# Attention with a chunked state: one multiply-and-add per head for the state update, and another order on TensorE

## Chip, cores, metric

One Trainium2 chip, one NeuronCore of it. The metric is the device time of one execution in microseconds (us).

## What is computed

The reference is a chain of three layers. This case touches only the first, an attention-like recurrence over S = 768 positions for B = 4 batches and H = 8 heads of D = 48, with a complex decay per position:

```python
def _attn_ref(q, k, v, a_re, a_im):
    mag = np.sqrt(a_re * a_re + a_im * a_im)
    scale = np.minimum(mag, 0.999) / (mag + 1e-06)
    a_re_n, a_im_n = (a_re * scale, a_im * scale)
    for t in range(S):
        ar, ai = (a_re_n[:, :, t, :, None], a_im_n[:, :, t, :, None])
        new_re = ar * S_re - ai * S_im
        new_im = ar * S_im + ai * S_re
        kv = np.einsum('bhd,bhe->bhde', k[:, :, t], v[:, :, t])
        S_re, S_im = (new_re + kv, new_im)
        y[:, :, t] = np.einsum('bhd,bhde->bhe', q[:, :, t], S_re)
```

Its rows then go through a layer of 8 experts (each row to the expert of its largest logit) and through a maxout layer of three products and an output product. All is float32.

## The kernel before

The program has three blocks one behind the other: `attention` (L101), `experts` (L907) and `last_layer`. Each engine runs a list of instructions of its own; the order on an engine is that of the code, and engines wait for each other on counting semaphores. A block begins when the one before it has ended on all engines.

**Tiling of attention.** The 768 positions are 6 tiles of 128 (`TILES`), the 32 heads of all batches 8 groups of 4 (`GROUPS`, `GH`). A tile and a group make one of 48 steps; n is the step's number, g its group. In a tile the positions are 4 chunks of 32 (`CHUNKS`). The complex state is carried as 96 rows (real and imaginary part of 48) per head. The decays become phases and logarithms, whose running sums over positions TensorE makes as products with triangular matrices; ScalarE turns them into `grow`, `fade`, `tail`, `fac` and the sines and cosines `trig`.

**What a group passes through.** GpSimd makes `qe` and `qn` (q times `grow`, rotated by `trig`), VectorE makes `ke` and `kn` (L584, L593) and `k3n`, the keys with `tail` (L601), each a step ahead. TensorE transposes `qn` and `kn` (`turned`, L781), ScalarE copies the results to `QT` and `KT` (L407, L412). `score` (L793) multiplies keys by queries within chunks, VectorE masks the scores into `SM` in two operations (`masks`, L621 and L625). One step later `key_values` (L807) multiplies keys by values, for each chunk, into two PSUM banks `KV`. VectorE then carries the state over the four chunks, below. `values` (L820, L825) adds queries times chunk states `M` and masked scores times values, and ScalarE copies the rows out (L423).

**The state over the chunks, on VectorE.** `first_state` (L640) writes `M` of chunk 0 from `state` and a factor. For each chunk j, `kept` (L645) multiplies `M[j]` of all four heads by the factors of that step, which it reads from `fac` spread over 48 columns, into `T`; `added` (L652, L654) adds the products from PSUM and writes `M[j + 1]`, or `state` after the last chunk:

```python
nc.vector.tensor_tensor(T[:, j % 2], M[:, g % 2, j], carried(g, CHUNKS + 1 + j), ALU.mult).then_inc(s["t_ok"], 1)
...
nc.vector.tensor_tensor(M[:, g % 2, j + 1], T[:, j % 2], new, ALU.add).then_inc(s["m_ok"], 1)
```

**Work for later heads between them.** In odd steps TensorE runs `near` (L762) and `phases` (L754 to L756) for a coming batch of two groups, and `onward` (L766), the tail sum, at the very end of the step; it waits until ScalarE has written `fade` (L389). In even steps it runs `factors` (L771), and `logits` (L843); `gate_rows` (L836) is in odd steps. ScalarE's part is `decays` (L387, L389) in odd steps and `tail` (L395), `whole` (L366), `fac` (L400), `trig` (L374 to L377) in even ones. The next half tile's decays are prepared in stages of one step each: stage 0 `flips` (L539) and squares, stage 1 `square_sum` (L518), `mag` (L340), `denominator` (L528) and `cap` (L533), stage 2 three logarithms and `turn` (L347 to L355), then `exact_den` (L544, L547) and `tangent` (L552), stage 3 `log_ratio` (L557), `log_decay` (L563), arctangent `ratio` (L359) and `signed` (L568). So four steps make one round of this work, and a tile holds two.

**The order on the engines.** It is written out by hand in one `step` function per engine: VectorE's at L656, TensorE's at L846, ScalarE's at L429. TensorE's step n is: transposes of q and k; in odd steps `gate_rows` and `near`; `score`; `values`; `phases` or `factors`; `logits`; `key_values` for group n - 1, which waits for VectorE's `state` of the step (L803), as it writes the `KV` banks that `added` reads; `onward`. VectorE's step has the pieces of the chain (`kept`, `added`) alternate with other work, and both masks in front of the last `added`. SP issues all loads of q, k, v and of the decays for the next tiles.

## Time and profile before

| | |
|---|---|
| median of 3 runs | 1109.41 us (1108.03 to 1109.7) |
| profiled execution, its own time | 1109.09 us |
| its span, first to last instruction | 1107.3 us |
| mean granted TensorE clock | 0.921 |
| TensorE busy, products | 1005.5 us (91%) |
| TensorE busy, weight loads | 865.6 us (78%) |
| VectorE busy | 650.0 us (59%) |
| ScalarE busy | 546.9 us (49%) |
| GpSimd busy | 209.7 us (19%) |
| last `added` of attention starts | 455.97 us |

The busy shares are means over the whole program. Attention takes the time up to about 460 us; behind it TensorE is busy nearly all the time. In the trace's lines an entry is line, engine, operation, output<-inputs; a number in brackets is the idle time of the engine just before the instruction and who ended it. PE is TensorE, PEld its weight loads, DVE VectorE, ACT ScalarE, POOL GpSimd.

### The profile page before, as it was taken

To read this page: it belongs to the slowest core of one execution; us is meant where nothing else is said; L and a number is where in the kernel's file an instruction comes from. 1 tells how busy PE (TensorE), PEld (TensorE's weight loads), DVE (VectorE), ACT (ScalarE), POOL (GpSimd) and SP (SyncE) were. 2 spreads that over 40 slices of the span, in tenths; PEclk is the share of its full clock that TensorE was granted. 3 is DMA by queue.
4 is the path that set the end of the run, shared out by engine and by line. 5 is a ranking of instruction groups with operands and counts; after the bars stand their busy time and mean duration, and the time that the engine had idled before them with its cause. 6 is when DMAs were issued, how large, how long until landed. Compare 5 with 4: busy or idle time off the path is not lost. (4 is left out here: it accounts for less than half of the span.)

```text
span 1107.3 us, 27373 instructions
## 1 busy us (share of the span) xinstructions
PE 1005.5 (91%) x10480; PEld 865.6 (78%) x10481; DVE 650.0 (59%) x1373; ACT 546.9 (49%) x899; POOL 209.7 (19%) x193
## 2 busy tenths in 40 slices
PE   5878788788888788889999999999899999999997
PEld 3456666666666667679999999999788888888986
DVE  5578888889888888656555655556731212121210
ACT  7678767777777765225544555444622122122211
POOL 2222212131322212051011110000022122222222
PEclk9678877888878878799999999999999999999999
DMA  9423433333442311382332233030000000000000
GB/s 182 83 50 69 102 73 82 80 73 84 85 87 52 73 28 43 121 309 63 128 135 82 75 128 121 1 115 0 1 1 29 1 29 1 29 12 18 22 8 29
DMA packets 172050, 74.86 MB, mean 68 GB/s; under 512 B 152864, under 2 KB 165280, under 8 KB 171936
## 3 DMA queue, kind: packets, MB, share of 16 engines
q1 hardware_dynamic: 165408, 59.15, 21.3%
q0 software_dynamic: 3072, 9.44, 2.5%
q10 hardware_dynamic: 3456, 4.72, 1.2%
q8 instruction: 75, 1.23, 0.5%
q14 instruction: 39, 0.32, 0.1%
HBM read 63.86 MB, written 9.44 MB: 66 GB/s over the span
## 5 line engine op out<-in xcount | busy, mean ns | idle before, releaser
L1203 PE MATMUL B<-xT,W 128*128 x1488 | 171.4, 275 | 2.5 <-issue 2.4
L1203 PEld LDWEIGHTS B<-xT,W 128*128 128x128 f32 x1488 | 169.1, 192 | 3.0 <-issue 3.0
L1125 DVE TENSOR_TENSOR W2l<-W,W2h 128x768 fp32r<-128x768 f32 x124 | 113.2, 955 | 36.6 <-ACT W2h L1025 36.0
L1393 PE MATMUL L<-zT,high 128*128 128x512 f32 x324 | 126.2, 389 | 2.6 <-DVE low L1349 2.6
L1393 PE MATMUL L<-zT,low 128*128 128x512 f32 x324 | 126.2, 390 | 0.0
L1393 PE MATMUL L<-zT_low,high 128*128 128x512 f32 x324 | 126.2, 389 | 0.0
L1025 ACT ACTIVATE W2h<-W 128x768 fp32r x124 | 104.4, 847 | 34.0 <-PE B L1221 31.6
L303 POOL TENSOR_TENSOR qn<-qe,trig 128x384 f32<-128x384 f32 x48 | 62.0, 1291 | 244.1 <-ACT trig L377 239.8
L1301 POOL TENSOR_TENSOR h_low<-h_full,hz 128x512 fp32r<-128x512 f32 x36 | 46.4, 1290 | 312.6 <-ACT hz L1334 312.6
L1366 DVE TENSOR_TENSOR m<-L,m 128x512 f32<-128x512 f32 x36 | 24.9, 692 | 129.8 <-PE L L1393 128.5
L1334 ACT ACTIVATE hz<-h_full 128x512 fp32r<-128x512 f32 x36 | 22.8, 632 | 148.1 <-DVE h_full L1372 148.1
L1013 ACT ACTIVATE hid_h<-B 128x512 fp32r<-128x512 f32 x62 | 37.0, 598 | 111.6 <-PE B L1203 111.6
L1117 DVE SCALAR_TENSOR_TENSOR hid_l<-B,hid_h 128x512 fp32r<-128x512 f32 x62 | 42.8, 692 | 83.2 <-ACT hid_h L1013 83.2
L645 DVE TENSOR_TENSOR T<-M,fac 96x192 f32<-96x192 f32 x192 | 90.1, 469 | 2.4
L1221 PE MATMUL B<-W2h,hid_h 128*128 128x384 f32 x248 | 85.8, 346 | 0.1
L807 PE MATMUL KV<-vblk,k3n 64*96 64x96 f32 x768 | 55.3, 294 | 31.7 <-DVE state L654 31.7
L1221 PE MATMUL B<-W2l,hid_h 128*128 128x384 f32 x248 | 83.6, 337 | 0.0
L807 PEld LDWEIGHTS KV<-vblk,k3n 64*96 64x96 f32 x768 | 47.2, 197 | 46.6 <-issue 46.5
L1221 PE MATMUL B<-W2h,hid_l 128*128 128x384 f32 x248 | 83.4, 336 | 0.0
L1393 PEld LDWEIGHTS L<-zT,high 128*128 128x128 f32 x324 | 60.8, 188 | 15.2 <-issue 2.8
L1393 PEld LDWEIGHTS L<-zT,low 128*128 128x128 f32 x324 | 60.8, 188 | 12.7
L1393 PEld LDWEIGHTS L<-zT_low,high 128*128 128x128 f32 x324 | 60.8, 188 | 12.5
(178 smaller groups left out, 2023.9 us busy)
## 6 DMA issues: line engine op xcount, KB each, us to landing
W<-in_moe_w SPq DMA_DIRECT2D x16, 1536.0 KB, 9.4
are<-in_a_re SPq DMA_DIRECT2D x12, 384.0 KB, 4.0
aim<-in_a_im SPq DMA_DIRECT2D x12, 384.0 KB, 5.3
qin<-in_q SPq DMA_DIRECT2D x24, 192.0 KB, 3.2
kin<-in_k SPq DMA_DIRECT2D x24, 192.0 KB, 3.5
vin<-in_v SPq DMA_DIRECT2D x24, 192.0 KB, 3.2
vblk<-in_v SPq DMA_DIRECT2D x96, 48.0 KB, 2.4
attention_rows<-ysb ACTq DMA_DIRECT2D x24, 192.0 KB, 3.1
```

The source lines that it names most:

```text
L303: nc.gpsimd.tensor_tensor(qn[:, p], x, trig[:, h:h + GH], ALU.mult).then_inc(s["q_nat"], 1)
L645: nc.vector.tensor_tensor(T[:, j % 2], M[:, g % 2, j], carried(g, CHUNKS + 1 + j), ALU.mult).then_inc(s["t_ok"], 1)
L807: ins = nc.tensor.matmul(KV[a][0:C2, h * 2 * D:(h + 1) * 2 * D], k3n[at, p, h].rearrange("p c d -> p (c d)"), vblk[at, gg * GH + h].rearra ...
L1013: nc.scalar.activation(hid_h[:, p, half * 512:(half + 1) * 512], banks[2 * p + half][:], ACT.Relu).then_inc(s["hid_high_ok"], 1)
L1025: nc.scalar.activation(W2h[:, g], w2raw[:, bass.ds(base + g * GC, GC)], ACT.Copy).then_inc(s["w2_high_ok"], 1)
L1117: nc.vector.scalar_tensor_tensor(out=hid_l[:, p, at], in0=banks[2 * p + half][:], scalar=0.0, in1=hid_h[:, p, at], op0=ALU.max, op1=ALU.su ...
L1125: nc.vector.tensor_tensor(W2l[:, g], w2raw[:, bass.ds(base + g * GC, GC)], W2h[:, g], ALU.subtract).then_inc(s["w2_low_ok"], 1)
L1203: ins = nc.tensor.matmul(banks[2 * p + half][:, j % 4 * P:(j % 4 + 1) * P], W1[:, w, c * FF + j * P:c * FF + (j + 1) * P], xf[:, bass.ds(x ...
L1221: ins = nc.tensor.matmul(banks[4 + p][:, 0:DM], h_[:, p, j * P:(j + 1) * P], w_[:, g, at:at + DM], start=(j == 0 and k == 0), stop=(j == K ...
L1301: nc.gpsimd.tensor_tensor(h_low[:, j], h_full[:, u % 2], hz[:, j], ALU.subtract).then_inc(s["h_low"], 1)
L1366: nc.vector.tensor_tensor(m2[:], banks[1 + 3 * (u % 2)][:], m1[:], ALU.max).then_inc(s["m2_ok"], 1)
L1393: ins = nc.tensor.matmul(out_, stationary(a_, c), moving(b_, c), start=(c == 0 and k == 0), stop=(c == count - 1 and k == 2))
```

## The change

The scratch tile `T` and its semaphore go. For each chunk, `added` is now four operations, one per head, each with the head's factor as a per-partition scalar read from `fac`: `M[j] * factor + KV`, written to `M[j + 1]` or `state`. `kept` goes. On VectorE `rotated`, `square_sum` and `log_ratio` stand ahead of the first `added`; `log_decay` and `flips` stand between chunks; `masks` is split into `own_mask`, ahead of the last `added`, and `over_mask`, behind it. On TensorE `key_values` of the group and `onward` of the batch leave the end of the step and stand in the next step, behind its transposes, `onward` first.

```diff
--- before.py
+++ after.py
@@ -134,7 +134,6 @@
         KT = sb("KT", [C2, 2, GW])
         SM = sb("SM", [P, 4, GH, CHUNK])
         M = sb("M", [C2, 2, CHUNKS, GH, D])
-        T = sb("T", [C2, 2, GH, D])
         state = sb("state", [C2, BH, D])
         ysb = sb("ysb", [P, 2, DM])
         xT = sb("xT", [P, 2, DM])
@@ -147,7 +146,7 @@
         names = ("cst_in tables_in a_in0 a_in1 q_in0 q_in1 q_in2 q_in3 v_in0 v_in1 v_in2 v_in3 zeroed squared summed mag_ok abs_re_ok den_ok rden_ok "
                  "den_log seed_ok logs_ok miss_den capped_ok ratio_ok angle_ok diff_ok lm_ok flip_ok turn_ok phi_sum "
                  "whole_ok phase_ok abs_ok trig_ok near_ok e_ok next_ok tail_ok f_ok fac_ok qe_ok ke_ok q_nat k_nat k3_nat "
-                 "q_turned k_turned q_ev k_ev q2b_ok scored masked kv_ok m_ok t_ok s_ok y_ok y_out "
+                 "q_turned k_turned q_ev k_ev q2b_ok scored masked kv_ok m_ok s_ok y_ok y_out "
                  "xt_ok xt_out lg_ok lg_out y_st0 y_st1 tri_ok self_squared").split()
         s = {n: sem(n) for n in names}
         a_in = [s["a_in0"], s["a_in1"]]
@@ -609,7 +608,7 @@
                 e = fac[:, h:h + GH, 0:CHUNKS].unsqueeze(3).broadcast_to([C2, GH, CHUNKS, HALF])
                 nc.vector.tensor_tensor(x[:, :, :, HALF:2 * HALF], x[:, :, :, 2 * HALF:3 * HALF], e, ALU.mult).then_inc(s["q2b_ok"], 1)
 
-            def masks(i, g):
+            def own_mask(i, g):
 
                 sm = SM[:, (g - 1) % 4]
                 wait(dve, s["scored"], G(1, i, g))
@@ -619,6 +618,12 @@
                 nc.vector.memset(mark[:], 0.0)
                 m = own.unsqueeze(1).broadcast_to([P, GH, 2, HALF])
                 nc.vector.copy_predicated(dst, m.bitcast(I32), src[:, :, 0::2]).then_inc(s["masked"], 1)
+
+            def over_mask(i, g):
+
+                sm = SM[:, (g - 1) % 4]
+                src = SC[:, 0:GH * 3 * HALF].rearrange("s (h x i) -> s h x i", h=GH, i=HALF)
+                dst = sm.rearrange("s h (x i) -> s h x i", i=HALF)
                 wait(dve, s["masked"], G(2, i, g, -1))
                 nc.vector.memset(mark[:], 0.0)
                 m = over.unsqueeze(1).broadcast_to([P, GH, HALF])
@@ -639,19 +644,17 @@
                 wait(dve, s["y_ok"], G(1, i, g, -3))
                 nc.vector.tensor_tensor(M[:, g % 2, 0], group_state(g), carried(g, CHUNKS), ALU.mult).then_inc(s["m_ok"], 1)
 
-            def kept(i, g, j):
+            def added(i, g, j):
+
+                h0 = (g - 2) % GROUPS * GH
                 wait(dve, s["m_ok"], G(4, i, g, -8 + j + 1))
-                wait(dve, s["s_ok"], G(1, i, g, -2))
-                nc.vector.tensor_tensor(T[:, j % 2], M[:, g % 2, j], carried(g, CHUNKS + 1 + j), ALU.mult).then_inc(s["t_ok"], 1)
-
-            def added(i, g, j):
-                wait(dve, s["t_ok"], G(4, i, g, -8 + j + 1))
                 wait(dve, s["kv_ok"], G(1, i, g, -1))
                 new = KV[j // 2][0:C2, 0:GH * 2 * D].rearrange("c (h a d) -> c h a d", a=2, d=D)[:, :, j % 2]
-                if j + 1 < CHUNKS:
-                    nc.vector.tensor_tensor(M[:, g % 2, j + 1], T[:, j % 2], new, ALU.add).then_inc(s["m_ok"], 1)
-                else:
-                    nc.vector.tensor_tensor(group_state(g), T[:, j % 2], new, ALU.add).then_inc(s["s_ok"], 1)
+                for h in range(GH):
+                    dst = M[:, g % 2, j + 1, h, :] if j + 1 < CHUNKS else state[:, h0 + h, :]
+                    ins = nc.vector.scalar_tensor_tensor(out=dst, in0=M[:, g % 2, j, h, :], scalar=fac[:, h0 + h, CHUNKS + 1 + j:CHUNKS + 2 + j],
+                                                         in1=new[:, h], op0=ALU.mult, op1=ALU.add)
+                ins.then_inc(s["m_ok"] if j + 1 < CHUNKS else s["s_ok"], 1)
 
             def step(i, g, static, more):
 
@@ -666,38 +669,32 @@
                     first_state(i, g)
                 if ahead:
                     faded(*following)
-                if chain:
-                    kept(i, g, 0)
-                if prep:
-                    carried_keys(i, g)
-                if chain:
-                    added(i, g, 0)
                 if ahead:
                     rotated(*following)
-                if chain:
-                    kept(i, g, 1)
                 if stage == 1:
                     square_sum(*hf[:2])
                 if stage == 3:
                     log_ratio(*hf[:2])
                 if chain:
+                    added(i, g, 0)
+                if prep:
+                    carried_keys(i, g)
+                if chain:
                     added(i, g, 1)
                 if batch:
                     reduced(*batch)
-                if chain:
-                    kept(i, g, 2)
                 if stage == 3:
                     log_decay(*hf[:2])
-                if chain:
-                    added(i, g, 2)
                 if stage == 0:
                     flips(*hf[:2])
                 if chain:
-                    kept(i, g, 3)
+                    added(i, g, 2)
                 if live:
-                    masks(i, g)
+                    own_mask(i, g)
                 if chain:
                     added(i, g, 3)
+                if live:
+                    over_mask(i, g)
                 if prep:
                     across(i, g)
                 if stage == 1:
@@ -848,11 +845,17 @@
                 prep, live = n < NG, n >= 1 and n - 1 < NG
                 batch = batch_at(i, g, more) if prep else None
                 odd = g % 2 == 1
+                before = (i, g - 1) if g else (i - 1, GROUPS - 1)
+                made = batch_at(*before, more or not g) if not odd and (not static or 0 < n <= NG) else None
                 if prep:
                     turned(i, g, "q")
                     turned(i, g, "k")
                 if static and n == 0:
                     onward(0, 1)
+                if made:
+                    onward(*made)
+                if n >= 2 and n - 2 < NG:
+                    key_values(*before)
                 rows = odd and n >= 5 and (n - 5) // 2 < NT
                 if rows:
                     gate_rows(i, g)
@@ -870,10 +873,6 @@
                     factors(*batch)
                 if not odd and n >= 6 and (n - 6) // 2 < NT:
                     logits(i, g)
-                if live:
-                    key_values(i, g)
-                if batch and odd:
-                    onward(*batch)
 
             def fill(count):
                 for _ in range(count):
```

## Rows read from the trace of the kernel before

**Rows 1.** Busy time in 50 us: PE, PEld, DVE, ACT, POOL; clock, DMA.

```profile
250.00:300.00 50.00, 41.16 (x795) 32.00 (x795) 44.15 (x114) 36.37 (x65) 12.36 (x12) 0.80 0.45 93
```

**Rows 2.** Waits from 60 to 440 us: us in total, times, longest.

```profile
ACT QT L407 <- PE TQ L781: 55.1, 34, 2.8
...
DVE ratio L544 <- ACT turn L355: 11.4, 10, 1.9
...
DVE ratio L528 <- ACT mag L340: 11.1, 10, 1.5
...
DVE k3n L601 <- PE KV L807: 4.2, 4, 1.7
```

**Rows 3.** VectorE in order of time, one period: start, duration, instruction.

```profile
258.18 1.13 DVE L568 SCALAR_TENSOR_TENSOR turn<-flip,ratio 128x768 f32<-128x768 f32 x1 [0.80 <-ACT ratio L359]
...
265.48 0.34 DVE L654 TENSOR_TENSOR state<-T,KV 96x192 f32<-96x192 f32 x1
...
273.89 0.96 DVE L528 TENSOR_TENSOR ratio<-turn,mag 128x768 f32<-128x768 f32 x1 [1.07 <-ACT mag L340]
...
282.88 0.96 DVE L544 SCALAR_TENSOR_TENSOR ratio<-ratio,turn 128x768 f32<-128x768 f32 x1 [1.90 <-ACT turn L355]
...
289.45 0.54 DVE L576 SCALAR_TENSOR_TENSOR phase<-whole,PH 128x384 f32<-128x384 f32 x1
...
293.66 1.13 DVE L568 SCALAR_TENSOR_TENSOR turn<-flip,ratio 128x768 f32<-128x768 f32 x1 [0.81 <-ACT ratio L359]
```

**Rows 4.** TensorE in order of time, same period.

```profile
257.19 1.60 PE L807 MATMUL KV<-vblk,k3n 64*96 64x96 f32 x16 [1.71 <-DVE state L654]
...
260.46 0.84 PE L836 MATMUL PH<-mats,ysb 128*128 128x128 f32 x3
...
265.96 0.92 PE L807 MATMUL KV<-vblk,k3n 64*96 64x96 f32 x16
...
268.53 0.55 PE L793 MATMUL SC<-QT,KT 96*32 96x48 f32 x32
...
269.82 1.53 PE L771 MATMUL LX<-mats,lm 128*96 128x9 f32 x16
```

**Rows 5.** ScalarE in order of time, same period.

```profile
268.20 0.59 ACT L407 ACTIVATE QT<-TQ 96x512 f32<-96x512 f32 x1 [1.77 <-PE TQ L781]
...
271.38 0.23 ACT L400 ACTIVATE fac<-LX 96x72 f32<-96x72 f32 x1 [1.04 <-PE LX L771]
...
280.24 0.83 ACT L349 ACTIVATE capped<-capped 128x768 f32<-128x768 f32 x1
...
280.98 0.92 ACT L350 ACTIVATE mag<-mag,soft 128x768 f32<-128x768 f32 x1
...
281.80 0.31 ACT L423 ACTIVATE ysb<-Y 128x192 f32<-128x192 f32 x1
...
282.01 0.83 ACT L355 ACTIVATE turn<-turn 128x768 f32<-128x768 f32 x1
```

**Rows 6.** Short VectorE operations behind attention: two of the timeline, one group by shape.

```profile
465.96 0.87 DVE L1072 TENSOR_TENSOR_SCAN cum<-cmat,B 128x24 f32<-128x24 f32 x8 [0.32 <-PE B L1159]
...
467.07 0.17 DVE L1075 TENSOR_TENSOR offs<-off,cum 128x8 f32<-128x8 f32 x1
...
L1132 DVE SCALAR_TENSOR_TENSOR wm<-saux,v_exp 128x1 f32 x31 | 6.6, 214 | 0.0
```

**Rows 7.** T products and adds: min/median/max ns, mean, two in time.

```profile
L645 DVE TENSOR_TENSOR T<-M,fac x192: 340/353/1167, 53.1 to 455.6; 96x192 f32<-96x192 f32 x192
L652 DVE TENSOR_TENSOR M<-T,KV x144: 337/345/351, 54.3 to 455.2; 96x192 f32<-96x192 f32 x144
...
L645 DVE TENSOR_TENSOR T<-M,fac 96x192 f32<-96x192 f32 x192 | 90.1, 469 | 2.4
...
262.44 0.34 DVE L645 TENSOR_TENSOR T<-M,fac 96x192 f32<-96x192 f32 x1
...
262.82 0.35 DVE L652 TENSOR_TENSOR M<-T,KV 96x192 f32<-96x192 f32 x1
```

## The prediction

> **What bounds the kernel now.** I read the windows first [rows 1]: in a stretch of 50 us in the middle of attention VectorE is busy for 44.15 us, TensorE for 41.16 at a granted clock of 0.80, ScalarE for 36.37. So VectorE is nearest to being the bound, but not alone. Then who waits for whom, from 60 to 440 us [rows 2]: VectorE's idle time is short waits for ScalarE, `ratio` (L544) for `turn` 11.4 us and `ratio` (L528) for `mag` 11.1 us, ten times each, and 4.2 us of `k3n` for the key-value products. ScalarE in turn waits 55.1 us for the q transposes. Then the order of time [rows 3]. The pattern repeats every four steps: VectorE's `turn` (L568) starts at 258.18 and again at 293.66, 35.48 us apart; by the ten waits each of [rows 2] the stage holds ten such periods. Inside this one stand waits of 1.07 for `mag`, 1.90 for `turn` and 0.81 for `ratio`.
>
> From 258.18 the chain that sets the pace is this. TensorE's products of the step wait until 257.19 for `state`; the transposes stand behind them and are done at 260.46, 3.27 us later, all at the lower of the two clock levels (products of 1.60 us against 0.92 at 265.96) [rows 4]; 3.27 - 1.60 leaves 1.7 for the transposes. From there TensorE has no gap up to the factors at 269.82. ScalarE's QT copy waits 1.77 us for the transposes, `fac` starts at 271.38 and waits 1.04 [rows 5], `mag` ends at 273.86, just before L528 at 273.89. From then on ScalarE works without a pause until `turn` (L355) ends at 282.84, 8.98 us later, and L544 starts at 282.88. From L544 to the next L568 it takes 10.78 us: VectorE's own work up to `phase` (289.45, ends 289.99), then 3.67 us of ScalarE (sines and arctangent).
>
> **Part 1: one multiply-and-add per head.** Per step four T products and four adds of 192 elements go, and 16 operations of 48 elements come. An operation's end overlaps the next by about 0.08 us: eight scans take 0.87 us in all, 0.10 each, while an 8-element subtraction lasts 0.17 [rows 6]. So an old one costs 0.35 - 0.08 = 0.27, or 0.38 where it waits for the one right in front of it (262.44 to 262.82) [rows 7]. Per step that is 8 x 0.27 and two to four times 0.11, 2.4 to 2.6 us, without disturbances.
>
> The new operation isn't in the trace. Forty-eight elements without a pointer: 0.17 + 40/960 = 0.21. A pointer scalar: the 1-element operation with one lasts 0.214, against 0.17 for 8 elements without, so +0.05. That is 0.26 long. What it costs in a row depends on whether the pointer's part overlaps: 0.13 if it is hidden wholly, 0.27 if pointer operations don't overlap at all. ScalarE shows the middle case: `mag` (L350), with a pointer bias, lasts 0.92 against 0.83 of L349 and still gives way 0.10 before its end (280.98 to 281.80) [rows 5]. I take **0.185** per operation, 0.74 per chunk, 2.96 per step: 0.3 to 0.5 more than the undisturbed old ones. A wait of 0.11 between chunks stays only where nothing is put between them, once in a period.
>
> Disturbances: T lasts 353 ns in the median and up to 1167, mean 469; the adds, which read PSUM, never exceed 351 [rows 7]. The long ones lie beside GpSimd. So T loses 0.12 x 192 = 22 us over the stage, and the new operations have the adds' operands (one SBUF tensor, one PSUM tensor). The Trainium skill (SBUF — State Buffer, "SBUF: two separate sides") states that a DVE operation with two SBUF inputs and a GpSimd operation lock each other out; the trace agrees, 351 against 1167 ns. I book little of the 22 us: in the step after L568 the three GpSimd products follow each other, and when T is gone `kn` meets the third. There I move 0.8 us from T to `kn`, and drop the 0.4 us of the last T.
>
> A rule speaks against this part. The Trainium skill (Perfetto Trace Analysis, "Optimizing Scalar/DVE Operations") puts about 60 ns on a DVE operation on SBUF, about 125 on PSUM, and advises larger operations; as an estimate by that page 16 small ones would cost 2.8 us and the eight old ones 2.3. The trace doesn't show the PSUM surcharge (345 against 353 ns), but the direction is that of my own sum.
>
> **Part 2: masks.** The second mask no longer stands right behind the first, whose end it waits for: 0.12 less, and its 0.13 comes behind `state`. Both help `state` to end earlier.
>
> **Part 3: `rotated` and the logarithms' difference ahead, all of a chunk in one place.** In the step with `phase` (289.45) two whole chunks now stand before it, 1.48, where T, M, T, M stood, 1.06. That is on the path: L544 to L568 grows by **0.42**, to 11.20. Behind `phase` nothing shows, since L568 waits for ScalarE.
>
> **Part 4: transposes ahead of the products.** The 16 products and the eight transposes stay, and no DMA moves; SP's waits on `q_nat`, `k_nat`, `y_ok` are far ahead. At 257.19 TensorE had been idle 1.71 us; the transposes (1.7) fit there, since their inputs are there (GpSimd and VectorE made them a step before). The products then start about when they did, and all behind them is 1.6 us earlier; the QT copy too, as ScalarE is free when it has released L568 at 258.18. At 265.96 the phases end, now 264.3; the next transposes follow at once instead of behind products and tail sum, so QT comes 3 us earlier than 268.20. The products of that step now wait behind transposes and tail sum for `state`. What is late next: VectorE's own chain. After L568 (1.06): `M` 0.66, `ke` 0.27, `kn` 1.27, four chunks 2.96, `k3n` 0.47, `flip` 0.47, first mask 0.21, and 0.08 to the end: `state` ends at 7.45 (before: 265.82 - 258.18 = 7.64). Then products and scores follow: +0.1, +0.86, scores to factors 1.29 (268.53 to 269.82), factors to `fac` 1.56, to the end of `mag` 2.48: **13.74**, against 15.68. Plus ScalarE's 8.98: L544 at 22.75, against 24.70. VectorE alone would be there at about 22.1, so it is ScalarE that ends this wait.
>
> **Sum.** Period: 22.75 + 11.20 = 33.95, 1.5 less; ten of them: 15 us. In the last tile the waits of `k3n` for products shrink by some 3 us, while its light steps and the two after them give back 1; in the first tile 0.5 us: in all **-17.5**. The profiled execution took 1109.09 us (span 1107.3), the median is 1109.41, 0.3 above: 1109.4 - 17.5 = **1092**. What follows attention starts behind it and is only shifted.
>
> **Rivals.** A period holds 24 new operations on the path (8 before `phase`, 16 before `state`), the last tile some 130 more: 370 x (price - 0.185).
> *Pointer hidden*, 0.13: 20 us less, 1072. For it: the old operations overlap by 0.08 at any length. Against: ScalarE's row, where the pointer comes on top.
> *Pointer operations don't overlap*, 0.27: 31 us more, 1123, **slower**. The place is VectorE between `kn` and `state`; it decides from 0.185 + 17.5/370 = 0.23 on. For it: twice the number of instructions, and no two such operations in a row in this trace. Against: the scans at 0.10, and ScalarE's overlap. The Trainium skill (VectorE: DVE Perf Modes, "Rules for kernel authors") says of chained DVE operations not to fuse for speed and to keep their count small; here the count doubles, and the trace leaves this open.
> *Products late*: they now stand behind transposes and tail sum, and the latter waits for `fade`. If VectorE then waits for the products in the even steps, the 1.95 us per period is lost and only 0.42 stays: 1109 + 4 = 1113; half of it lost: 1103. Against: between `state` and the first chunk stand 1.5 us of other work at least, 2.3 and more in the steps of a period, and the products take 0.92 to 1.6. It can bite in the last tile, where `k3n` already waits.
>
> **Chances.** Forecast 0.50, its own range 1083 to 1101 (a price of 0.16 to 0.21). Hidden pointer 0.20. No overlap 0.14. Products late 0.16, half of it above 1105. A measurement of this kernel tells 0.2%, 2.2 us, from no change. Faster: 0.50 + 0.20 + half of the last = 0.78; within it 0.06; slower 0.16. The range takes the hidden pointer's end and most of the late products: 1072 to 1112; beyond it are the dearer pointer operations.
>
> **What would show it.** Right: 16 operations of 0.25 to 0.28 us in each step, 0.18 to 0.19 apart, none much longer; QT's wait for the transposes, 55.1 us, below 20; the wait of L528 gone or under 0.3; that of L544 still there, ended by ScalarE; that of L568 about 0.8 or more; periods of 33.9 us. Wrong: a distance above 0.23 or below 0.15; waits of the first chunk for the products in the periods; the new operations stretched beside GpSimd; a clock below the 0.80 of before in the periods.

## The result, and the profile after

The changed kernel takes 1101.34 us in the median of five executions (1098.83 to 1104.51) against 1109.41 (1107.62 to 1110.06) before: ratio 0.9931, 95% interval 0.9905 to 0.9958. A second series on another occasion, run c0_change_again below, gave 0.9954 [0.9935, 0.9974]. So it is faster, by 5 to 8 us where 17.5 were forecast: right in direction, less than half in size. The profiled execution took 1099.45 us, 9.64 less than that of before (1109.09). From the starts of `state` and of `turn` these 9.64 us split like this: the ten periods 9.63 less, the stretch from the last L567 to the last `state` 1.99 less, the start of attention up to the second L567 1.26 more, everything behind the last `state` 0.8 more.

Line numbers are one to three lower than before: L568 is now L567, L544 is L543, L528 is L527; the transposes are L778, the products L804, the row transposes (`gate_rows`) L833, the logits L840. The multiply-and-add is L655.

The span is 1097.7 us. From the page of the changed kernel, the group of the new operation (busy, mean ns; idle before it); then its tile view (duration min/median/max in ns):

```profile
L655 DVE SCALAR_TENSOR_TENSOR M<-M,fac,KV 96x48 f32<-96x48 f32 x576 | 112.2, 253 | 6.6 <-PE KV L804 5.8
```

```profile
L655 DVE SCALAR_TENSOR_TENSOR M<-M,fac,KV x576: 247/253/263, 55.9 to 445.3; 96x48 f32<-96x48 f32 x192
```

The operation lasts 0.253 us and none takes more than 0.263 (into `state`, 0.260). The waits from 60 to 440 us, to be read against [rows 2] (us in total, times, longest):

```profile
PE PH L840 <- DVE phase L575: 27.2, 17, 2.5
...
ACT xT L442 <- PE PH L833: 11.4, 15, 2.1
...
DVE ratio L543 <- ACT turn L354: 11.1, 9, 1.5
...
DVE M L655 <- PE KV L804: 4.4, 4, 2.2
DVE ratio L527 <- ACT mag L339: 3.5, 3, 2.4
...
ACT QT L406 <- PE TQ L778: 2.3, 5, 0.9
```

QT's wait is down from 55.1 to 2.3 us, that of L527 from 11.1 to 3.5, and L543's stays. New is ScalarE's wait for the row transposes, 11.4 us in 15 places, and TensorE's wait for `phase` ahead of the logits has 27.2 us in 17 places, where before it had 16.0 in 9. Here is one ordinary period on VectorE, the counterpart of [rows 3]:

```profile
184.06 1.12 DVE L567 SCALAR_TENSOR_TENSOR turn<-flip,ratio 128x768 f32<-128x768 f32 x1 [0.71 <-ACT ratio L358]
...
187.32 0.77 DVE L655 SCALAR_TENSOR_TENSOR M<-M,fac,KV 96x48 f32<-96x48 f32 x4
...
196.02 0.54 DVE L575 SCALAR_TENSOR_TENSOR phase<-whole,PH 128x384 f32<-128x384 f32 x1
...
198.57 0.95 DVE L527 TENSOR_TENSOR ratio<-turn,mag 128x768 f32<-128x768 f32 x1
...
207.49 0.96 DVE L543 SCALAR_TENSOR_TENSOR ratio<-ratio,turn 128x768 f32<-128x768 f32 x1 [1.14 <-ACT turn L354]
...
218.79 1.13 DVE L567 SCALAR_TENSOR_TENSOR turn<-flip,ratio 128x768 f32<-128x768 f32 x1 [0.71 <-ACT ratio L358]
```

L567 to L567 is 34.73 us. L527 waits for nothing any more; L543 starts 23.43 after L567, and from there to the next L567 it takes 11.30. Four multiply-and-adds start and are done in 0.77, with the next operation 0.70 behind their start: (0.70 + 0.08 - 0.253) / 3 = 0.176 from one to the next. TensorE [rows 4] and ScalarE [rows 5] in the middle of the same period:

```profile
193.99 1.53 PE L768 MATMUL LX<-mats,lm 128*96 128x9 f32 x16
196.71 1.44 PE L840 MATMUL PH<-wg,xT 128*128 128x16 f32 x6 [1.19 <-DVE phase L575]
197.98 1.07 PE L778 MATMUL TQ<-mats,qn 128*96 128x128 f32 x4
198.84 1.06 PE L778 MATMUL TK<-mats,kn 128*96 128x128 f32 x4
199.84 1.60 PE L804 MATMUL KV<-vblk,k3n 64*96 64x96 f32 x16
201.37 0.90 PE L833 MATMUL PH<-mats,ysb 128*128 128x128 f32 x3
```

```profile
195.55 0.23 ACT L399 ACTIVATE fac<-LX 96x72 f32<-96x72 f32 x1 [1.09 <-PE LX L768]
...
197.09 0.94 ACT L339 ACTIVATE mag<-seed,tiny 128x768 f32<-128x768 f32 x1
...
202.30 0.49 ACT L442 ACTIVATE xT<-PH 128x384 f32<-128x384 f32 x1 [0.48 <-PE PH L833]
...
206.63 0.83 ACT L354 ACTIVATE turn<-turn 128x768 f32<-128x768 f32 x1
```

`mag` ends 13.97 us after L567. From there to the end of `turn` it is 9.43 us, not the 8.98 of before: xT waits 0.48 for the row transposes in the middle of ScalarE's run. These stand behind a TensorE that waited 1.19 for `phase` and then did transposes and products slowly. The windows around it (same columns as [rows 1]) show the clock:

```profile
190.00:195.50 5.50, 5.09 (x138) 4.21 (x135) 5.41 (x25) 3.26 (x8) 0.00 (x0) 1.00 0.06 11
198.00:201.30 3.30, 3.30 (x25) 2.77 (x25) 3.21 (x9) 3.27 (x8) 0.44 (x1) 0.50 0.85 169
```

At 2.4 GHz (1.00) before the wait, at 1.2 GHz (0.50) behind it. The period at 253.16 is the counter-example: there the same group of transposes takes 0.62 and 0.60 and the products 0.92, xT doesn't wait, `mag` to `turn` is 8.82, and the period is 33.78 us. TensorE waited 1.19 for `phase` there too, so that wait doesn't always cost the clock.

The product groups in the step ahead of `mag` depend on the clock in the same way. TensorE in the period at 253.16 and in the one at 358.29:

```profile
260.60 0.92 PE L804 MATMUL KV<-vblk,k3n 64*96 64x96 f32 x16 [0.79 <-DVE state L655]
...
362.33 0.86 PE L822 MATMUL Y<-vin,SM 32*32 32x48 f32 x32
...
366.68 0.92 PE L804 MATMUL KV<-vblk,k3n 64*96 64x96 f32 x16
```

In the first the products wait 0.79 for `state` and start 7.44 after L567. In the second TensorE comes out of slow groups (values 0.86, at the higher clock 0.54) and has no gap: the products start at 8.39, though `state` had ended at 7.28.

**Ten periods**, before: 33.93, 35.31, 35.32, 35.59, 35.31, 35.31, 35.48, 35.48, 36.93, 35.32. After: 31.06, 34.36, 34.54, 35.43, 34.73, 34.37, 33.78, 34.37, 36.98, 34.73. Seven are 0.6 to 1.7 shorter, the first 2.9, and two, the 35.43 and the 36.98, gain next to nothing. These two hold, ahead of `mag`, a pause of TensorE in the middle of a group of equal products (in order of time; the last line is VectorE's):

```profile
158.73 0.76 PE L768 MATMUL LX<-mats,lm 128*96 128x9 f32 x7
160.45 0.93 PE L768 MATMUL LX<-mats,lm 128*96 128x9 f32 x9 [0.96 <-issue]
...
330.42 0.54 PE L822 MATMUL Y<-vin,SM 32*32 32x48 f32 x30
332.47 0.33 PE L822 MATMUL Y<-vin,SM 32*32 32x48 f32 x2 [1.51 <-issue]
332.73 2.73 PE L768 MATMUL LX<-mats,lm 128*96 128x9 f32 x16
```

```profile
338.00 0.96 DVE L527 TENSOR_TENSOR ratio<-turn,mag 128x768 f32<-128x768 f32 x1 [2.44 <-ACT mag L339]
```

No semaphore releases the second part of the group ("issue"); what does is found in the last experiment. Behind the 1.51 the factors take 2.73 instead of 1.53 (the lower clock again), and L527, which elsewhere waits 0.70 at most, waits 2.44. A third pause, of 1.41 us, lies in the period at 218.79, far behind `mag`, in the factors of the other even step. That period is an ordinary one (34.37), so this pause costs nothing:

```profile
245.63 0.34 PE L768 MATMUL LX<-mats,lm 128*96 128x9 f32 x2
247.38 1.27 PE L768 MATMUL LX<-mats,lm 128*96 128x9 f32 x14 [1.41 <-issue]
```

### The profile page after: what moved, and what is told of

Same layout as the page of the kernel before. It is cut to its first block and busy times, and to the rows that moved or that the text cites. A ratio compares the mean times of both kernels' runs of the same rounds, so it can differ in the third digit from the quotient of the medians.

```text
span 1097.7 us, 27569 instructions
## 1 busy us (share of the span) xinstructions
PE 1001.9 (91%) x10480; PEld 860.7 (78%) x10481; DVE 657.1 (60%) x1757; ACT 546.5 (50%) x899; POOL 204.7 (19%) x193
## 5 line engine op out<-in xcount | busy, mean ns | idle before, releaser
L1024 ACT ACTIVATE W2h<-W 128x768 fp32r x124 | 104.5, 847 | 33.9 <-PE B L1220 31.5
L655 DVE SCALAR_TENSOR_TENSOR M<-M,fac,KV 96x48 f32<-96x48 f32 x576 | 112.2, 253 | 6.6 <-PE KV L804 5.8
L302 POOL TENSOR_TENSOR qn<-qe,trig 128x384 f32<-128x384 f32 x48 | 55.3, 1151 | 243.2 <-ACT trig L376 240.0
L804 PEld LDWEIGHTS KV<-vblk,k3n 64*96 64x96 f32 x768 | 49.3, 208 | 34.3 <-issue 34.3
L804 PE MATMUL KV<-vblk,k3n 64*96 64x96 f32 x768 | 58.3, 307 | 14.5 <-DVE state L655 14.5
```

The source lines that it names most:

```text
L302: nc.gpsimd.tensor_tensor(qn[:, p], x, trig[:, h:h + GH], ALU.mult).then_inc(s["q_nat"], 1)
L655: ins = nc.vector.scalar_tensor_tensor(out=dst, in0=M[:, g % 2, j, h, :], scalar=fac[:, h0 + h, CHUNKS + 1 + j:CHUNKS + 2 + j], in1=new[:, ...
L804: ins = nc.tensor.matmul(KV[a][0:C2, h * 2 * D:(h + 1) * 2 * D], k3n[at, p, h].rearrange("p c d -> p (c d)"), vblk[at, gg * GH + h].rearra ...
L1024: nc.scalar.activation(W2h[:, g], w2raw[:, bass.ds(base + g * GC, GC)], ACT.Copy).then_inc(s["w2_high_ok"], 1)
```

## The experiments

Theory A, mine, in the expectations: the gain comes from TensorE's order, and the multiply-and-add is a wash. Edits are against the changed kernel. Each ratio is to the kernel before in the same series.

**TensorE's order as before, VectorE's part of the change.** (It keeps the split masks and the new places of `rotated`.)

```diff
-                if made:
-                    onward(*made)
-                if n >= 2 and n - 2 < NG:
-                    key_values(*before)
...
+                if live:
+                    key_values(i, g)
+                if batch and odd:
+                    onward(*batch)
```

> VectorE's part of the change alone (one multiply-and-add per head, its order, split masks), TensorE in the order of before. Theory A (most of the gain is TensorE's order): the ScalarE waits of VectorE for mag and turn stay at about 11 us each, and two whole chunks ahead of phase cost 0.4 us per period, so periods of 35.3 to 35.8 us and 1106 to 1113 us. Rival B (the multiply-and-add itself brings it, by the disturbances of T that go): periods of 34.4 to 34.8 us and at most 1102 us.

1112.31 us, ratio 1.003 [1.0007, 1.0053]. The waits, 60 to 440 us:

```profile
ACT QT L406 <- PE TQ L778: 50.6, 32, 2.9
...
DVE ratio L543 <- ACT turn L354: 13.6, 10, 1.5
DVE ratio L527 <- ACT mag L339: 10.9, 10, 1.4
```

The old waits are all back, and the periods, 35.49 in the mean, are those of before (35.40). VectorE's part alone brings nothing or costs 0.3%.

**TensorE's order of the change, VectorE as before**, with `T`, `kept` and both masks together:

```diff
+            def kept(i, g, j):
...
+                nc.vector.tensor_tensor(T[:, j % 2], M[:, g % 2, j], carried(g, CHUNKS + 1 + j), ALU.mult).then_inc(s["t_ok"], 1)
```

> TensorE's part alone (key-value products and tail sum behind the next step's transposes), VectorE with T, eight operations a step and the order of before. Theory A: the wait for the q transposes shrinks from 55 to under 5 us, mag ends 13.8 to 14.1 us after L568, L544 to L568 stays at 10.8, periods of 34.0 to 34.3 us: 1095 to 1099 us, faster than the full change by 0.2% to 0.5%. Rival B: within 2 us of the kernel before. A third case: the first chunk's add waits for the products, as T stands between state and it only, and gives back half: 1102.

1100.13 us, ratio 0.992 [0.9888, 0.9953]: the whole gain, though a little above the 1095 to 1099 expected. Periods 34.00 in the mean, 33.6 to 34.3 where no pause falls, so 0.4 shorter than the change's own; the last tile takes 57.5 us from L568 to `state` instead of the change's 52.6 (56.5 in c0_change_again). `k3n`, early in the old order, waits 15.1 us for the late products:

```profile
DVE k3n L601 <- PE KV L807: 15.1, 12, 3.1
```

**Two operations per chunk in the change's own order**, T product and add for all four heads, the add behind its product:

```diff
-                for h in range(GH):
...
+                nc.vector.tensor_tensor(T[:, j % 2], M[:, g % 2, j], carried(g, CHUNKS + 1 + j), ALU.mult).then_inc(s["t_ok"], 1)
+                wait(dve, s["t_ok"], G(4, i, g, -8 + j + 1))
...
+                nc.vector.tensor_tensor(dst, T[:, j % 2], new, ALU.add).then_inc(s["m_ok"] if j + 1 < CHUNKS else s["s_ok"], 1)
```

> The full change in all its orders, but each chunk again as T = M * factor and T + KV, two operations for four heads. Per chunk 0.27 + 0.385 = 0.655 us against 0.70. Theory A (the multiply-and-add by itself brings nothing): within 3 us of the full change, T mean again near 0.45 us beside GpSimd. Rival B (the multiply-and-add helps, as T collides with GpSimd): 5 us or more slower than the full change.

1102.9 us, ratio 0.9952 [0.9931, 0.9972], the change's own; periods 34.33 in the mean against 34.39 of c0_change_again. This mean is made of two differences that cancel: the first period is 34.40 instead of 31.06, the nine others are some 0.4 shorter. `T` is stretched beside GpSimd as ever:

```profile
L654 DVE TENSOR_TENSOR T<-M,fac x192: 342/347/1162, 56.9 to 447.3; 96x192 f32<-96x192 f32 x192
```

With the three runs A is shown for the time as a whole: TensorE's order brings the gain, and one multiply-and-add per head is worth what two operations for four heads are.

**A constant instead of the pointer.** It leaves out the decay of the state between chunks (all factors 0.9).

```diff
-                    ins = nc.vector.scalar_tensor_tensor(out=dst, in0=M[:, g % 2, j, h, :], scalar=fac[:, h0 + h, CHUNKS + 1 + j:CHUNKS + 2 + j],
+                    ins = nc.vector.scalar_tensor_tensor(out=dst, in0=M[:, g % 2, j, h, :], scalar=0.9,
```

> The full change, with the constant 0.9 in place of the factor read from fac: this leaves out the decay between chunks. It prices the pointer: without it an operation lasts 0.20 instead of 0.253 us and starts 0.125 us after the one before instead of 0.176. Then 24 operations of a period are 1.2 us shorter; if they are on the path as forecast, periods of 33.2 us and 12 to 16 us less in all. If ScalarE's and TensorE's chains bound the periods: 3 to 6 us less.

1089.03 us, ratio 0.9825 [0.9802, 0.9847], 14 us below the change in the same series.

```profile
L655 DVE SCALAR_TENSOR_TENSOR M<-M,KV x576: 183/191/201, 55.0 to 436.3; 96x48 f32<-96x48 f32 x192
```

The pointer costs 0.062 us in each operation (253 - 191), and none of it overlaps: the operation behind four of them starts 0.45 us after the first, with the pointer 0.70. The time is in the range expected, but not for the reason expected, which was periods of 33.2 us: they are 33.92 in the mean, as VectorE now waits in them for ScalarE at all three places, 49 us in all. The profiled executions lie 9.3 us apart (1091.45 and 1100.77). Of these 4.6 are in the periods and 5.5 in the last tile, 51.0 us against 56.5, with 0.8 lost elsewhere; and that tile differs by as much between other versions.

**Where do the missing 0.45 us of a period like the one at 218.79 go?** Claim: `phase` stands behind two whole chunks, TensorE waits for it ahead of the logits, and all behind them, down to the row transposes, is late for xT. Three edits, `reduced` one chunk earlier, the logits behind the next step's transposes, and both:

```diff
-                if chain:
-                    added(i, g, 1)
                 if batch:
                     reduced(*batch)
+                if chain:
+                    added(i, g, 1)
```

```diff
+                if odd and n >= 7 and (n - 7) // 2 < NT:
+                    logits(i, g - 1)
...
-                if not odd and n >= 6 and (n - 6) // 2 < NT:
+                if n == NG + 4:
                     logits(i, g)
```

> The full change, with phase ahead of the second chunk on VectorE. If the stretch from L544's successor through phase to the next turn (ratio, arctangent) is on the path as forecast: 0.70 us less per period (the second chunk's four operations at 0.175), 34.4 to 33.7 us, 6 to 7 us less in all than the full change. If VectorE's total work is the bound: no change, within 1.5 us.

> The full change, with the gate logits behind the next step's transposes. Theory A (the missing 0.45 us of a period: TensorE stands idle for phase in front of the logits, so the transposes and products behind them come later and at the lower clock, then the row transposes, then ScalarE's xT): the wait of xT falls from 11.4 to under 5 us, mag to turn 8.9 instead of 9.4, periods of 33.9 to 34.0: 4 us less than the full change. Rival C (only phase being late matters): no change, within 1.5 us.

> The full change with both edits: phase ahead of the second chunk, logits behind the next step's transposes. If the missing part of the periods is TensorE idle for phase: no period above 34.1 us except where TensorE pauses inside a group; common period 33.5 to 33.9, ratio to the kernel before 0.989 to 0.993. If the two edits act on the same wait: no better than either alone, common period 33.9.

The change itself ran again beside the version with the logits late:

> The changed kernel itself, as the measure for the three others on this chip. Ratio to the kernel before between 0.990 and 0.996; periods of 34.4 us with one or two longer by 1 to 2.6 us where TensorE pauses inside a group of products.

| | us | ratio | common period | `mag` to `turn` | mean period | last tile |
|---|---|---|---|---|---|---|
| the change again | 1103.1 | 0.9954 [0.9935, 0.9974] | 34.36 | 9.42 | 34.39 | 56.5 |
| `phase` early | 1101.58 | 0.9932 [0.9907, 0.9958] | 33.7 to 34.2 | 8.98 | 33.84 | 56.6 |
| logits late | 1099.48 | 0.9934 [0.9909, 0.9959] | 33.9 to 34.7 | 8.98 | 34.42 | 54.0 |
| both | 1097.98 | 0.991 [0.9874, 0.9946] | 33.7 to 34.2 | 8.98 | 33.85 | 55.5 |

ScalarE with `phase` early, around the place where xT waited:

```profile
198.68 0.49 ACT L442 ACTIVATE xT<-PH 128x384 f32<-128x384 f32 x1
```

There the wait is gone and 8.98 back in each of the three: this part is shown. (In total xT waits 16.8 us with `phase` early, 6.2 with the logits late; most of it now lies 1.4 to 1.8 us behind L567, outside the stretch from `mag` to `turn`.) `phase` early was to shorten L543 to L567 by 0.70 as well and did so by 0.19, to 11.11: L567 no longer waits for ScalarE, so VectorE's own work ends last there. What is left is TensorE: with `phase` early `state` ends at 7.10, but the products start at 7.38 to 7.93, most of them without a gap in front, as at 248.88:

```profile
255.79 0.81 PE L763 MATMUL LX<-lm,mats 128*128 128x384 f32 x2
256.53 0.92 PE L804 MATMUL KV<-vblk,k3n 64*96 64x96 f32 x16
```

In the total the gain is hard to find, and both expectations on the time missed in part. With the logits late two periods are 33.91 and 33.93, as forecast, four are 34.2 to 34.7, and three hold pauses (35.47, 36.25, 36.10). Their mean, 34.42, is the change's, so that the median is 3.6 us lower, near the 4 expected, is luck; the last tile is 2.5 shorter. With `phase` early the periods are 5.5 us shorter in sum (ten times 34.39 - 33.84), but the median is only 1.5 lower. The version with both, whose common periods were expected at 33.5 to 33.9, is the lowest of all that compute everything; its interval overlaps that of the change.

**Row transposes ahead of the products**, so that xT can't wait for them:

```diff
                     onward(*made)
-                if n >= 2 and n - 2 < NG:
-                    key_values(*before)
                 rows = odd and n >= 5 and (n - 5) // 2 < NT
                 if rows:
                     gate_rows(i, g)
+                if n >= 2 and n - 2 < NG:
+                    key_values(*before)
```

> The full change, with the row transposes (gate_rows) ahead of the key-value products in odd steps. Theory A (what was missing is ScalarE's xT, which waits for the row transposes that now stand behind the products): the wait of xT, 11.4 us from 60 to 440 us, falls below 3; from the end of mag to the end of turn 8.8 to 8.9 us instead of 9.4; periods of 33.9 us instead of 34.4: 4 to 5 us less than the full change. Rival C (the path is longer through TensorE's lower clock as such, wherever the rows stand): mag to turn stays at 9.4 and the time within 1.5 us.

1123.69 us, ratio 1.0127 [1.0095, 1.0158], a miss: no gain but 20 us lost. TensorE, then ScalarE:

```profile
209.29 0.87 PE L833 MATMUL PH<-mats,ysb 128*128 128x128 f32 x3 [2.79 <-issue]
```

```profile
209.03 0.16 ACT L472 ACTIVATE lg<-PH 128x16 f32<-128x16 f32 x1
```

The row transposes write the bank out of which ScalarE first has to copy the logits (`lg`, at the end of its sines). The trace calls the wait "issue", but it ends 0.1 us behind `lg`. In the change the products fill it; here they queue behind it, and `added` waits 27.7 us for them. The order of the change, products first, is thus better than it looks from xT alone.

**Products ahead of the tail sum**, on top of both edits above:

```diff
-                if made:
-                    onward(*made)
...
                     key_values(*before)
+                if made:
+                    onward(*made)
```

> As the kernel with phase early and logits late, and with the key-value products ahead of the tail sum in even steps. In the last tile VectorE waits 0.9 to 2.2 us at a time for these products behind transposes and tail sum; 0.75 us less in each of three or four such steps: 2 to 3 us less than that kernel, periods unchanged. Rival: ScalarE's tail comes 0.9 us later in each even step, and fac with it: mag later, periods up to 0.5 us longer, no gain.

1101.87 us, ratio 0.994 [0.9917, 0.9964]; `mag` 14.3 to 14.7 after L567 instead of 13.6 to 14.1, common periods 34.4 to 34.7, half a microsecond longer, as its rival case had it. `added` waited only 6.6 us for products and now waits 3.4, which is too little to pay for it.

**What are the pauses?** In the change's trace the three above follow TensorE's product number 1831, 3196 and 4562, some 1365 apart (the expectations count some products twice and give numbers 21 to 38 higher): a matter of the place in the program (P), or of these groups (Q)? The 16 products that fill the start became four narrow ones each (each counts twice in the records, so 96 more there):

```diff
-                for _ in range(count):
-                    nc.tensor.matmul(Y[:, 0:3 * P], mats[:, C_TRI, :], mats[:, C_ID:C_ID + 3, :].rearrange("p c d -> p (c d)"), start=True, stop=True)
+                for _ in range(count * 4):
+                    nc.tensor.matmul(Y[:, 0:96], mats[:, C_TRI, :], mats[:, C_ID, 0:96], start=True, stop=True)
```

> The full change, with each of the 16 fill products at the start as four of a quarter of the width, 48 products more ahead of everything else. Theory P (TensorE's pauses of 1 to 2 us belong to a place in its list of instructions, every 1375 products or so, as when new instructions are brought in): they come at the same count from the start, near 1853, 3230, 4603, thus 48 products earlier in the work, in another group of the step. Rival Q (they belong to a time, or to a group of products): they stay in the factors at 158 and 245 us and in the values at 331 us, at counts 48 higher. The time moves by up to 4 us either way, as the pauses then hit other places.

1100.72 us, ratio 0.9932 [0.9907, 0.9956]. Within the ten periods pauses stand behind product 3572, 4937 and 5185: neither at the old numbers nor at the old places of the work. Then the DMA queues gave the hint. This is the change in the microsecond from 158 on:

```profile
q8 instruction: 1, 0.02, 5.8%
```

It is one packet, 16 KB of instructions, 5.8% of 16 engines' microsecond long, 0.93 us; it ends at 158.9, and TensorE goes on at 160.45. Held against all pauses of over 0.3 us within scores, values and factors, 49 in the 13 traces to then, before's included, each ends 1.21 to 1.59 us behind the end of such a packet, while the packets come some 7 us apart. So there was a theory to test: TensorE waits for its own instructions. One packet's worth more of filling products, 128 by the records, should bring the pauses back to the change's groups:

```diff
-                for _ in range(count):
...
+                for _ in range(count * 5):
+                    nc.tensor.matmul(Y[:, 0:96], mats[:, C_TRI, :], mats[:, C_ID, 0:96], start=True, stop=True)
```

> TensorE's pauses again, the change with more filling products at the start. New theory (I): TensorE waits for its own instructions. In the traces so far the 49 pauses of over 0.3 us within a group of like products end 1.21 to 1.59 us behind the end of a 16 KB instruction packet of DMA queue 8, and such packets come one per 136.5 recorded products of attention on average. Each of the 16 filling products is now five of quarter width; one counts as two in the records, so 128 records come on top, which hold two instructions each and no waits. If 16 KB are those 256 instructions, all the work behind is shifted by exactly one packet, and it meets the packets' ends where the change did: pauses at the change's counts (1852, 3227, 4600) plus 128, about 1980, 3355, 4728, within 15, in the same groups (the factors, the factors, the masked scores' products), in the fourth and the ninth of the ten periods. Shifted by 96 records before (0.7 of a packet) they lay elsewhere (3610, 5000, 5248). Every pause again ends 1.2 to 1.6 us behind the end of a packet. Time: the change's, 1101 to 1104 us, perhaps 1 to 5 us later for the longer start. Rival (II): pauses have another cause (transfers of the inputs, chance); then they need not come back to those groups, and those that come stand at no fixed distance to the instruction packets.

```profile
165.05 0.76 PE L768 MATMUL LX<-mats,lm 128*96 128x9 f32 x7
166.99 0.93 PE L768 MATMUL LX<-mats,lm 128*96 128x9 f32 x9 [1.18 <-issue]
...
336.72 0.54 PE L822 MATMUL Y<-vin,SM 32*32 32x48 f32 x30
338.86 0.35 PE L822 MATMUL Y<-vin,SM 32*32 32x48 f32 x2 [1.60 <-issue]
```

To the product the same places as in the change: seven factors, pause, nine; 30 values, pause, two. The third (253.27) is in the factors as well, all in the periods forecast, and the periods (34.28, 34.38, 35.68, 34.70, 34.03, 34.36, 33.76, 37.25, 34.71 from the second on) repeat those of the change within 0.6 us, one by one. Each ends 1.30 to 1.49 us behind a packet. And the counts are 1959, 3324 and 4690, each 128 above the change's 1831, 3196 and 4562. A pause in the first period comes back too (465 in the change, 593 here). TensorE's records from the start to the middle pause, the change, then this version (PE's count is the first in brackets):

```profile
0.00:245.90 245.90, 197.84 (x3196) 143.94 (x3198) 206.80 (x660) 184.39 (x307) 59.02 (x65) 0.82 0.45 89
```

```profile
0.00:251.80 251.80, 201.27 (x3324) 153.47 (x3326) 206.82 (x660) 183.94 (x307) 59.33 (x65) 0.85 0.43 87
```

The time, 1110.77 us, ratio 1.0036 [1.0017, 1.0054], is beyond what was expected: attention begins 6.5 us later (second L567 at 55.19), and what stands behind it takes 655.9 instead of 652.1; why the latter grows is open. So the cause of the pauses is shown: TensorE reaches the end of a block of instructions before the next has been loaded. The Trainium skill (Runtime: NRT & Kernel Launch, "Instruction fetch mechanics") describes this refill in blocks of 16 KiB and calls the cost of crossing a boundary mostly hidden; here most crossings are, and those that show, with 0.3 to 2.1 us, lie in the stretch of short products (scores, values, factors). Only pauses within a group can be told from other waits, so there may be more.

## Why the prediction was right in direction and wrong in size

The step that failed is the period in the sum: 33.95 us, of which `mag` at 13.74 and ScalarE's 8.98 were too short, and in which TensorE's pauses and its wait ahead of the logits stood at nothing. The ten periods averaged 34.44. The profiled executions differ by 9.6 us where 17.5 were forecast. Of the 7.9 us missing, about 5.4 are in the ten periods, 1.8 in the first tile and 0.8 behind attention. The medians differ by 8.1, in the second series by 5.1.

**Part 1, price: right.** 0.176 us per operation against 0.185, in the middle case of the three, the pointer on top of a normal overlap. From the figures of the Trainium skill (Perfetto Trace Analysis, "Optimizing Scalar/DVE Operations") 2.8 us was the estimate for the 16 operations of a step; 16 x 0.176 is 2.8. That page's advice of larger operations, which it gives for a saturated engine, finds no support here: with two large ones per chunk the time was the same (e7_two_ops_new_order).

**Part 1, disturbances: right for the new operations.** None was stretched: 0.263 at most, `T` up to 1.167. This agrees with the Trainium skill (SBUF — State Buffer, "SBUF: two separate sides"), which names a VectorE operation with two SBUF inputs, or in a two-port mode, as one that GpSimd's can lock out. Half of `T`'s 22 us moved to others: `kn` has a mean of 771 ns now, 592 before, 8.6 us over 48; `flip`, `ke` and L556 add 2.7. The prediction booked 0.8 us on `kn` and nothing on `flip`, which now takes 0.90 beside GpSimd's `qe` in three periods where it took 0.55 before.

```profile
L592 DVE TENSOR_TENSOR kn<-ke,trig 128x384 f32<-128x384 f32 x48 | 37.0, 771 | 9.2 <-ACT trig L376 5.5
```

```profile
189.19 0.90 DVE L538 TENSOR_SCALAR flip<-are 128x768 fp32r<-128x768 f32 x1
```

**Part 2, masks:** not tried by itself, so not shown; it is contained in VectorE's part, which brought nothing.

**Part 3: its own term right, its consequence missed.** L543 to L567 is 11.30, forecast 11.20. But a later `phase` also lets TensorE wait ahead of the logits, and that was booked at nothing; from there comes xT's wait below.

**Part 4: the mechanism right, its two times too short.** QT's wait is below 20, L527's is gone outside the pauses but for 0.39 us in one period. "`mag` ends 13.74": in the seven ordinary periods 13.6 to 14.6. Where it is later than forecast, `state` ends at 7.64 instead of 7.45, with `flip` at 0.90 (two periods), or TensorE, in the slower stretches of its clock, isn't through with transposes and tail sum when `state` is (three, one of them among those two). "ScalarE's 8.98": 9.43 in three of the seven, with xT's wait, and 8.8 to 9.0 in the others. Here I took it that only `state` would hold the products back and nothing ScalarE's run.

**Sum: the term that was mis-sized.** The period. By 218.79: 13.61 + 9.43 + 0.03 + 11.30 = 34.37 instead of 33.95. Ten were to take 339.5 us and took 344.35:
- the seven ordinary ones 3.2 more than forecast: 0.7 from L543 to L567, 2.5 up to the end of `turn` (xT three times 0.45; `mag` 1.5 in sum, its early cases deducted; ScalarE's shortest, 8.82, gives 0.3 back);
- the two with pauses 4.5 more. They gained 0.16 and -0.05 on before;
- the first 2.9 less.

And ten of before took 354.0, not 354.8: I had taken both lengths from the period at 258.18, which is 0.17 longer than the usual one. So 9.63 came out where 15 stood. The other 0.3 is rounding (10 x 1.5). Before has pauses too:

```profile
251.19 0.34 PE L771 MATMUL LX<-mats,lm 128*96 128x9 f32 x2
252.33 1.27 PE L771 MATMUL LX<-mats,lm 128*96 128x9 f32 x14 [0.80 <-issue]
```

This one cost nothing: its period is 35.31 like its neighbours. But it lies in the same factors as the change's pause at 245.73, which cost nothing either. Ahead of `mag` before has no pause in its ten periods, so whether the old order would have covered one there isn't shown. A stretch of lower clock there, behind the products at 336.94 (transposes 1.06), cost the old order 1.6 us: the period of 36.93. Every instruction that is moved or added changes which group of the work stands at the end of an instruction block. The periods with pauses are longer than the others by 1.2 us in all with `phase` early and by 5.1 with the logits late, so a few us between good versions can be theirs.

Last tile: -1.99, forecast -2, but between versions it has 51 to 57.5 us, so this agreement says little. First tile: 1.26 longer instead of 0.5 shorter in this profile, in c0_change_again 0.8 shorter, so a difference of this size is within the spread.

**Rivals.** Pointer hidden: no, 0.062 of it shows. No overlap (0.27): no. Products late: `added` waits 4.4 us, four times, between 60 and 440 us; no. The case that came is the likeliest one, 0.3 us beyond the end of its own range (1101); the range given held it.

## What to carry to other kernels

When a reorder frees a chain, ask which waits the new order brings: here a later `phase` let TensorE wait, and behind it a copy of ScalarE waited for late transposes, 0.45 us in three of seven ordinary periods. And don't put an engine's pauses and slow stretches at nothing: ahead of `mag` they cost up to some 3 us of a period, while the one looked at elsewhere cost nothing. Look in the DMA queues for instruction packets when an engine pauses at "issue" within a group, and see where they fall in both versions before crediting an edit with a microsecond. Take the period length from all periods, not from the one that was read in detail. Fusing two vector operations into one with a per-partition scalar that must be issued per head is an even trade at this size, so look for the gain in who waits for whom.

## What the runs showed of the hardware

- TensorE waits for its own instructions: pauses of 0.3 to 2.1 us within groups of short products, each ending 1.2 to 1.6 us behind a 16 KB packet of the instruction queue (all 53 in 14 traces), two to five in each version, before included. A shift by one block brings them back to the same product; a shift by 0.7 of one moves them elsewhere. Ahead of `mag` one costs up to 3.2 us of a period (37.54 against 34.36 in c0_change_again), with the lower clock that can follow it; one of 1.41 us in the factors of the other even step costs nothing.
- A per-partition scalar read from SBUF adds 0.062 us to a 48-element VectorE operation (253 against 191 ns), and in a row of such operations it shows in full.
- The same TensorE group ran at 1.2 GHz behind a wait of 1.19 us in one period and at 2.4 GHz behind an equal one in another.
- VectorE's operations with one SBUF tensor, one PSUM tensor and a pointer are not stretched beside GpSimd; half of what was gained there was lost again by other VectorE operations (`kn` 592 to 771 ns, `flip` 583 to 670 in the mean).
